# Gated attention: the state update on GpSimd, loads and stores on SyncE

### What is the reference?

```python
B, H, S, D = q.shape                      # 4, 8, 768, 48
f = 1.0 / (1.0 + np.exp(-f_logit))
state = np.zeros((B, H, D, D))
for t in range(S):
    state = f[:, :, t, :, None] * state + np.einsum('bhd,bhe->bhde', k[:, :, t], v[:, :, t])
    y[:, :, t] = np.einsum('bhd,bhde->bhe', q[:, :, t], state)
x = y.transpose(0, 2, 1, 3).reshape(B * S, H * D)     # 3072 x 384
# logits = x @ w_gate; each of 8 experts takes its 384 best tokens
# out[mask] = relu(x[mask] @ w1[e]) @ w2[e]
# h = x @ w_in; result = (h * cos(h)) @ w_out
```

### What was edited?

GpSimd computes the state and its decay, in SBUF, from a copy `u` that ScalarE makes of the product in PSUM; VectorE does neither. SyncE issues the loads of v, which ScalarE issued, and the stores of y, five chunks behind. Loads of the first chunks are ordered z, q and k, v by need, and the weight pieces 0 to 2 come with the pieces 3 to 5. k is scaled ahead of q. The filler is gone, and the last chunk's own part goes to a PSUM bank of its own, ahead of the turn of y.

```diff
-    FILL = 1
+    FILL = 0
+    STORE_LAG = 5
...
+        u = sb("u", [P, NP, D], where=big)
...
+        py_last = ps[:, 0, :]
...
# SyncE
+                if first:
+                    load_z(0, 0, DP)
+                    load_qk(0, 0, DP)
+                    load_z(1, 1, DP)
+                    load_v(0, 0)
+                    load_qk(1, 1, DP)
+                    load_z(2, 2, DP)
+                    sp.wait_ge(pads_set, 1)
...
+                    load_v(1, 1)
+                    load_qk(2, 2, DP)
+                    load_v(2, 2)
+
+                for c in range(SLOTS if first else 0, NC):
                     n = bi * NC + c
                     s = c % SLOTS
...
+                    sp.wait_ge(f_done, n - SLOTS + 1)
+                    load_z(n, s, D)
+                    sp.wait_ge(qt_done, n - SLOTS + 1)
+                    load_qk(n, s, D)
+                    if not first or c > SLOTS:
+                        sp.wait_ge(y_done, n - SLOTS)
+                        load_v(n - 1, (c - 1) % SLOTS)
+                    if not first or c >= STORE_LAG:
+                        store_y(n - STORE_LAG, (c - STORE_LAG) % 2)
+                    if first:
+                        load_piece(n - SLOTS, c - SLOTS)
+                    else:
                         sp.wait_ge(w_first_hi, n - NC + 1)
+                    load_piece(n, c)
...
# GpSimd
                 nc.gpsimd.tensor_copy(total[:, n % NC], after[:, :, 0]).then_inc(total_kept, 1)
+                if n % NC:
+                    b, c = n // NC, n % NC - 1
+                    pool.wait_ge(u_copied, b * (NC - 1) + c + 1)
+                    if c == 0:
+                        i = nc.gpsimd.tensor_copy(state[:], u[:])
+                    else:
+                        pool.wait_ge(sdec_done, b * (NC - 1) + c)
+                        i = nc.gpsimd.tensor_tensor(state[:], u[:], sdec[:, c % 2], ALU.add)
+                    i.then_inc(state_done, 1)
+                    pool.wait_ge(state_done, b * (NC - 1) + c + 1)
+                    pool.wait_ge(total_kept, n + 1)
+                    pool.wait_ge(y_done, b * NC + c)
+                    nc.gpsimd.tensor_tensor(sdec[:, 1 - c % 2], state[:], total[:, n % NC, :, None].to_broadcast([P, NP, D]), ALU.mult).then_inc(sdec_done, 1)
                 if n == 3:
                     route_constants()
                 if n == 5:
                     levels()
                 if n == 7:
                     coarse_constants()
                 if n == 9:
                     next_constants()
...
# ScalarE
-                act.wait_ge(y_copied, n + 1)
-                act.dma_start(x_dram[bass.ds(n * P, P), :], y[:, c % 2, :]).then_inc(y_stored[c % 2], 16)
...
-                    if not last or c < NC - 2:
-
-                        act.dma_start(vin[:, (c + 2) % SLOTS], values(n + 2)).then_inc(v_loaded[(c + 2) % SLOTS], 16)
                     if c < NC - 1:
                         act.wait_ge(ks_turned, bi * (NC - 1) + c + 1)
-                        if older:
-                            act.wait_ge(u_done, bi * (NC - 1) + c)
                         nc.scalar.copy(ks[:].rearrange("p h d -> p (h d)"), pt).then_inc(ks_done, 1)
                     if older:
                         y_over(bi if c > 0 else bi - 1, (c - 1) % NC, n - 1)
+                    if c < NC - 1:
+                        act.wait_ge(u_done, bi * (NC - 1) + c + 1)
+                        if older:
+                            act.wait_ge(state_done, bi * (NC - 1) + c)
+                        nc.scalar.copy(u[:], pu).then_inc(u_copied, 1)
...
# VectorE
+                nc.vector.tensor_tensor(kt[:, c % 2, :, :], zqk[:, c % SLOTS, 2], after[:, :, 1:C + 1], ALU.mult).then_inc(kt_done, 1)
                 nc.vector.tensor_tensor(qt[:, c % 2, :, :], zqk[:, c % SLOTS, 1], b[:, :, 1:C + 1], ALU.mult).then_inc(qt_done, 1)
-                nc.vector.tensor_tensor(kt[:, c % 2, :, :], zqk[:, c % SLOTS, 2], after[:, :, 1:C + 1], ALU.mult).then_inc(kt_done, 1)
...
-                        if c > 0:
-                            dve.wait_ge(sdec_done, bi * (NC - 1) + c)
                         decays(n + 1, (c + 1) % NC)
...
-                    if c < NC - 1:
-                        dve.wait_ge(u_done, bi * (NC - 1) + c + 1)
-                        if c == 0:
-                            i = nc.vector.tensor_copy(state[:], pu)
-                        else:
-                            dve.wait_ge(sdec_done, bi * (NC - 1) + c)
-                            i = nc.vector.tensor_tensor(state[:], pu, sdec[:, s], ALU.add)
-                        i.then_inc(state_done, 1)
-                        dve.wait_ge(state_done, bi * (NC - 1) + c + 1)
-                        nc.vector.tensor_tensor(sdec[:, 1 - s], state[:], after[:, :, 0:1].to_broadcast([P, NP, D]), ALU.mult).then_inc(sdec_done, 1)
...
# TensorE
                     if last and c == NC - 1:
                         earlier(n - 1, c - 1, None)
+                        pe.wait_ge(least_set, 1)
+                        nc.tensor.transpose(pt[0:1, 0:P], least[:, 0:1], ident[:]).then_inc(least_turned, 1)
+                        pe.wait_ge(v_loaded[(NC - 1) % SLOTS], B * (16 * NC // SLOTS))
+                        inside(n, NC - 1, True)
...
-                    if older:
-                        for i in range(FILL):
-                            nc.tensor.matmul(pt[:, 0:P], ident[:], ident[:], start=True, stop=True)
                     if c < NC - 1:
 
                         pe.wait_ge(v_loaded[c % SLOTS], bi * (16 * NC // SLOTS) + 16 * (c // SLOTS + 1))
                         if older:
-                            pe.wait_ge(state_done, bi * (NC - 1) + c)
+                            pe.wait_ge(u_copied, bi * (NC - 1) + c)
```

More of the change, by code:

```diff
@@ L276, in build @@
         u_done = sem("u_done")
+        u_copied = sem("u_copied")
         state_done = sem("state_done")
@@ L522, in body, with load_z, load_qk, load_v @@
             def body(bi, first, last):
-                for c in range(NC):
+                def load_z(n, s, rows):
+                    for a in range(2):
+                        sp.dma_start(zqk[DP * a:DP * a + rows, s, 0], chunk(n, a, rows)[:, 0]).then_inc(z_loaded[s], 16)
+                def load_qk(n, s, rows):
+                    for a in range(2):
+                        sp.dma_start(zqk[DP * a:DP * a + rows, s, 1:3], chunk(n, a, rows)[:, 1:3]).then_inc(qk_loaded[s], 16)
+                def load_v(n, s):
+                    sp.dma_start(vin[:, s], values(n)).then_inc(v_loaded[s], 16)
@@ new lines, in store_y, with load_piece @@
+                def store_y(n, s):
+                    sp.wait_ge(y_copied, n + 1)
+                    sp.dma_start(x_dram[bass.ds(n * P, P), :], y[:, s, :]).then_inc(y_stored[s], 16)
+                def load_piece(n, c):
+                    sp.dma_start(w_raw[:, piece(n)], wfirst_dram[:, piece(n)]).then_inc(w_stream[c], 16)
+                if first:
[6 more added lines that the diff above has]
+                    sp.wait_ge(pads_set, 1)
+                    for a in range(2):
+                        sp.dma_start(back[DP * a:DP * a + D, :, 2 * D:2 * D + E], wg_dram.rearrange("(j a d) e -> a d j e", a=2, d=D)[a]).then_inc(wg_loaded, 16)
+                    load_v(1, 1)
+                    load_qk(2, 2, DP)
+                    load_v(2, 2)
@@ L543, in body @@
-                    if first and c < 2:
-                        sp.dma_start(vin[:, s], values(n)).then_inc(v_loaded[s], 16)
-                    if not first:
-                        sp.wait_ge(w_first_hi, n - NC + 1)
-                    sp.dma_start(w_raw[:, piece(n)], wfirst_dram[:, piece(n)]).then_inc(w_stream[c], 16)
+                    sp.wait_ge(f_done, n - SLOTS + 1)
+                    load_z(n, s, D)
+                    sp.wait_ge(qt_done, n - SLOTS + 1)
+                    load_qk(n, s, D)
@@ new lines, in body @@
+                    if not first or c > SLOTS:
[6 more added lines that the diff above has]
+                    else:
+                        sp.wait_ge(w_first_hi, n - NC + 1)
+                    load_piece(n, c)
+                if last:
+                    sp.wait_ge(y_done, NT - SLOTS)
+                    load_v(NT - 1, (NT - 1) % SLOTS)
+                    for n in range(NT - STORE_LAG, NT):
+                        store_y(n, n % 2)
@@ L715, in tanh, with yT_over @@
                 nc.scalar.activation(f_tokens, z, ACT.Copy, bias=0.5, scale=0.5).then_inc(f_done, 1)
-            def yT_over(n):
+            def yT_over(n, final=False):
                 act.wait_ge(y_done, n + 1)
-                nc.scalar.copy(yT[:].rearrange("p a t -> p (a t)"), py).then_inc(yT_copied, 1)
+                nc.scalar.copy(yT[:].rearrange("p a t -> p (a t)"), py_last if final else py).then_inc(yT_copied, 1)
             def y_over(bi, c, n):
@@ L781, in body @@
                 if last:
-                    yT_over(n)
+                    yT_over(n, True)
```

(40 more changed lines are left out.)

### Where does the old version spend its time?

One profiled execution on the slowest core, in us unless ns is written; L12 is line 12 of the kernel. 1 busy time (PEld: TensorE's weight loads), 2 busy tenths in 40 slices (PEclk: granted clock), 3 DMA queues, 4 the chain that ended last, 5 costly groups with the idle time before them and its releaser, 6 DMA issues.

```text
span 857.0 us, 15447 instructions
## 1 busy us (share of the span) xinstructions
PE 793.5 (93%) x5602; PEld 769.1 (90%) x5602; DVE 495.5 (58%) x992; ACT 464.6 (54%) x864; POOL 98.9 (12%) x161
## 2 busy tenths in 40 slices
PE   4988989577699999999999999999999999999995
PEld 4877778476699999999999999999999999999995
DVE  6999999677425642662555266245516634661662
ACT  3666665444626932872494277249417733852542
POOL 1343001000210111002010201200020120001001
PEclk9999999768799999999999999999999999999998
DMA  8987788930174434171444327143422724160000
GB/s 220 269 239 210 231 228 270 220 63 0 34 171 148 88 79 140 46 148 55 147 73 75 127 73 147 55 147 53 94 91 111 138 62 149 31 116 28 1 1 28
DMA packets 27798, 98.64 MB, mean 115 GB/s; under 512 B 4400, under 2 KB 7472, under 8 KB 25840
## 3 DMA queue, kind: packets, MB, share of 16 engines
q0 software_dynamic: 8480, 40.90, 22.5%
q1 hardware_dynamic: 12656, 46.75, 17.4%
q10 hardware_dynamic: 6624, 10.49, 4.6%
HBM read 88.68 MB, written 9.44 MB: 114 GB/s over the span
## 4 chain that ended last, share of the span: by engine, by line
PE 76%; DVE 7%; ACT 1%; issue 1%; POOL 0%; DVEq 0%; ACTq 0%
PE ps L1401 23%; PE ps L1403 23%; PE ps L1402 23%; PE ps L1326 2%; PE ps L1396 1%; PE ps L1408 1%; DVE junk L1084 1%; DVE after L938 1%; ACT junk L824 1%; DVE b L942 0%; DVE ohl L1163 0%; DVE junk L1063 0%; PE ps L1226 0%; PE ps L1246 0%; DVE at L977 0%
## 5 line engine op out<-in xcount | busy, mean ns | idle before, releaser
L1401 PE MATMUL ps<-m_hi,w_hi 128*128 128x384 f32 x384 | 130.6, 340 | 0.2 <-DVE m_lo L1188 0.2
L1403 PE MATMUL ps<-w_hi,h_lo 128*128 128x384 f32 x384 | 129.7, 338 | 0.0
L1402 PE MATMUL ps<-w_lo,h_hi 128*128 128x384 f32 x384 | 129.3, 337 | 0.0
L1402 PE MATMUL ps<-m_lo,w_hi 128*128 128x384 f32 x384 | 129.0, 336 | 0.0
L1401 PE MATMUL ps<-w_hi,h_hi 128*128 128x384 f32 x384 | 128.9, 336 | 0.0
L1403 PE MATMUL ps<-m_hi,w_lo 128*128 128x384 f32 x384 | 128.9, 336 | 0.0
L1175 DVE SCALAR_TENSOR_TENSOR h_lo<-ps,h_hi 128x384 fp32r<-128x384 f32 x64 | 35.7, 557 | 151.6 <-ACT h_hi L850 151.6
L850 ACT ACTIVATE h_hi<-ps 128x384 fp32r<-128x384 f32 x64 | 31.5, 492 | 145.2 <-PE ps L1403 145.2
L1195 DVE TENSOR_TENSOR h_lo<-turn,h_hi 128x384 fp32r<-128x384 f32 x128 | 70.9, 554 | 57.6 <-ACT h_hi L873 57.6
L883 ACT ACTIVATE turn<-ps,quarter 128x384 f32<-128x384 f32 x128 | 73.8, 577 | 45.8 <-PE ps L1403 45.7
L877 ACT ACTIVATE turn<-turn 128x384 f32<-128x384 f32 x128 | 67.5, 528 | 42.4 <-DVE turn L1205 42.4
(11 more groups left out here) (238 smaller groups left out, 1521.9 us busy)
## 6 DMA issues: line engine op xcount, KB each, us to landing
w_lo<-in_w_dram POOLq DMA_DIRECT2D x16, 1536.0 KB, 11.2
w_raw<-in_w_dram SPq DMA_DIRECT2D x14, 1536.0 KB, 7.0
zqk<-in_zqk_dram SPq DMA_DIRECT2D x42, 192.0 KB, 3.5
w_raw<-in_wfirst_dram SPq DMA_DIRECT2D x24, 256.0 KB, 4.0
w_lo<-in_wfirst_dram POOLq DMA_DIRECT2D x2, 3072.0 KB, 19.3
vin<-in_vpad_dram ACTq DMA_DIRECT2D x22, 256.0 KB, 4.0
x_rows<-y ACTq DMA_DIRECT2D x24, 192.0 KB, 3.4
zqk<-in_zqk_dram SPq DMA_DIRECT2D x42, 96.0 KB, 3.1
```

What stands on the lines that cost most here:

```text
L1401: nc.tensor.matmul(out, w[0], x[0], start=first, stop=False)
L1402: nc.tensor.matmul(out, w[0], x[1], start=False, stop=False)
L1403: return nc.tensor.matmul(out, w[1], x[0], start=False, stop=last)
```

### How long did it take before?

| | |
|---|---|
| median of 3 runs | 861.73 us (860.83 to 863.19) |
| profiled execution: its time, its span | 858.76 us, 857.0 us |
| granted TensorE clock, mean over the span | 0.971 |
| TensorE, VectorE, ScalarE, GpSimd busy, whole span | 93%, 58%, 54%, 12% |
| 100 to 120 us: TensorE, VectorE, ScalarE, GpSimd busy | 17.39, 18.91, 12.69, 0.75 us |
| 100 to 120 us: granted clock, DMA share, GB/s | 1.00, 0.77, 214 |
| 20 to 40 us: DMA share, GB/s | 1.05, 265 |

### What was predicted before the run?

VectorE was taken to pace the attention at 5.97 us a chunk, falling to about 5.4 by a chain averaged with TensorE. Shorter chunks -11, constants +7, start and end -4 summed to -8: 853.5 us, range 846 to 861.

### Faster or slower?

The edit hardly moved the run time (-0.48%).

The changed kernel takes 856.45 us (median of 7 runs, 854.62 to 860.67), the kernel before 861.73 us (7 runs, 860.83 to 863.48). The ratio is 0.9952, with a 95% interval of 0.9935 to 0.9969. The medians are 5.3 us apart; the ratio puts the gain at 4.1 us (2.7 to 5.6). The profiled executions lie closer together (spans of 855.0 and 857.0 us), since the profiled one of before, at 858.76 us, was quicker than any of its seven runs.

A forecast was written before the change was run, and what follows sets the result against it.

The forecast's parts named there:

- The constants on GpSimd: Attention stage: search constants start some 4.5 us later, VectorE waits for the total behind them; 5.5 plus 1 to 2, +7 us.
- The spacing: Attention chunks: the chain over ScalarE's u, tanh and f, averaged with TensorE's time, gives about 5.4 us a chunk, from 5.97.
- its listed terms, 1.7, 2.65 and 1.2: Chain in us: f about 1.7 behind u, two scans and a reciprocal 2.65, two masks 1.2; about 5.7 claimed.
- TensorE's 5.17: TensorE per chunk: 5.97 us less 0.80, for the lost filler (about 0.38) and its wait for masked scores (0.42).
- VectorE, put at 5.04 us a chunk: VectorE per chunk: 5.97 us less 0.93, for state add (0.35), decay (0.36) and the gap before the scan (0.22).
- The gain over the stage: Attention stage: shorter chunks, about 5.4 us each, over some 22 chunks; -11 us.
- Start and end: Start: loads by need, no weight pieces among the first, about -2.5 us; end: last chunk's inner product early, no filler, -1.5.

### Why was the prediction right?

The kernel was forecast at 853.5 us, 8.2 us faster, in a range of 846 to 861; it took 856.45, 5.3 us faster by the medians. The direction and the two large mechanisms held: shorter chunks, and a price for the constants on GpSimd. Two gains of the sum were too large, that over the stage (-11, measured -7.9) and that at the end (-1.5, measured -0.2).

**The main cause.** VectorE set the pace of the attention, with scans 5.8 to 6.0 us apart, and the change takes the state add and its decay off it. Scans in an undisturbed stretch then come 5.4 us apart. With these two operations put back on VectorE, and the loads, the stores, the filler and the last chunk as changed, they come 5.97 us apart again and the kernel took 861.73 us, a ratio of 1.0006 (0.9983 to 1.003) to the kernel before: by the medians the gain is gone. The same move loses more than half of what it could bring, because GpSimd now does the state, waits for it, and only then builds its search constants, while VectorE's next scan waits for a total that stands behind them. With the constants dealt out three steps per chunk the kernel took 849.80 us, 6.65 us less than as changed, and the attention ended 6.69 us earlier.

The traces divide the gain otherwise than the medians do. At the end of the attention the changed kernel leads by 3.4 us, and the one with state and decay back on VectorE still by 2.8, nearly all of it from the earlier start. There the move of the state is worth 7.4 us with the constants dealt out (152.95 against 145.60), but only 0.7 as it was made (152.95 against 152.29). The shorter chunk and the price of the constants are shown; how the 5.3 us divide between the move and the start is not settled.

**The constants on GpSimd, forecast at +7.** The forecast was that the state comes ahead of the constants in GpSimd's list, so that they start 4.5 us later in the chunk and VectorE waits for the total behind them. This held: 6.7 us of the attention, of which the large block of chunk 9 takes 5.6 (from chunk 10 to chunk 14 27.31 us, and 21.74 with the constants dealt out) and the two smaller ones 1.3 (34.12 against 32.84 from chunk 4 to 10). What I hadn't seen is how the large block costs that much. VectorE waits 4.3 us for the total. TensorE idles 4.9 us behind it, and then its next two groups run at a granted clock of 0.50 to 0.52 and take 3.76 us in place of 2.03. The Trainium skill, in TensorE: Matmul & The Clock Gate, section "What's actually happening", says that the array's clock is throttled by default and that activity releases it; the trace agrees, at 0.50 behind the idle time and 1.00 afterwards. So a stall of the pacing engine costs more than its own length when TensorE's clock falls behind it. No run parts the two shares, but the places fit: the scan right behind the wait comes 4.0 us late (9.38 us behind the one before, against 5.41 with the constants dealt out), and the other 1.6 come in the three chunks behind it.

**The spacing, forecast as 5.4 us by a chain.** ScalarE copies u, then computes tanh and f for the chunk after next, and VectorE's scans wait for f. I forecast that this chain takes about 5.7 us against one period (its listed terms, 1.7, 2.65 and 1.2, add up to 5.55), which averages with TensorE's 5.17 to 5.4. That held. With GpSimd's two operations cut to a quarter of the columns, qt was as short as before the change (0.71 us on average), yet the spacings were 5.09 and 5.71 in turn, 5.40 on average, and VectorE idled for f in every second chunk. With u copied behind f the spacing was 5.2, close to the 5.17 reckoned for TensorE, though some scans still waited for f. What the forecast missed is that VectorE, put at 5.04 us a chunk, has its qt slowed from 0.68 to 1.09 us by GpSimd and is itself full at 5.4. That both limits fall on the same 5.4 is luck.

**The gain over the stage, forecast at -11: the mis-sized term.** From the scan of chunk 2 to that of chunk 23 the kernel before took 122.66 us (18.42 to 141.08), 5.84 per chunk, and the kernel with the constants dealt out 114.80 (16.36 to 131.16), 5.47 per chunk: 7.9 us and not 11. The step that failed took one chunk for all of them. (Some 22 times the difference of 5.97 and 5.4 would even be 12.5, not the 11 of the sum.) The chosen chunk took 5.97 us, but others take 5.79; the last chunk of each batch computes no state and takes 5.1 to 5.2 before and 5.0 after, so it gains next to nothing; and near the start of each batch (chunks 8, 14 and 20) the scan waits for f after the change as well, with 5.8 to 6.0 us against 6.1 before.

**Start and end, forecast at -2.5 and -1.5.** In the trace the scan of chunk 2 comes 2.0 us earlier, near the forecast. The end gains 0.2: from the last scan to the first maximum over the logits 14.44 us (137.85 to 152.29) against 14.63 (141.08 to 155.71). In the changed kernel the last chunk's inner product comes early, but the turn of the y before it now stands between it and the product with the state. From the last scores on, this part takes 8.81 us (143.48 to 152.29) against 9.39 (146.32 to 155.71), which is 0.6 less; 0.4 of it is lost ahead of them, where TensorE waits for qt, slowed from 0.68 to 1.08 us. Of start and end together the medians show nothing, as the kernel with the state back on VectorE says, at 861.73 us; whether they are real in runs without a profile stays open, because the search behind the attention varies by about as much as they bring.

By the traces the sum is then -2.0 - 7.9 + 6.6 - 0.2 = -3.5 at the end of the attention (3.4 read off). The medians say -5.3. The rest lies in the stages behind, which the change doesn't touch and whose length differs between executions. So part of what brought the measured time near the forecast of -8 is no term of the sum: the attention alone was forecast to gain more than twice what its trace shows.

### What carries over to other kernels?

When work is moved to an engine that stands at 12%, look at what already stands in its list and who waits for it: here one block of constants, nearly harmless while the engine only kept totals (VectorE waited 0.56 us behind it), came to stand between a late input and a result that the pacing engine needs, and dealing it out in small steps took the kernel from 856.45 to 849.80 us and so more than doubled the gain. Size a term over a loop by the time from its first to its last turn, not by one chosen turn; a batch's first and last chunks had other limits. Where two chains end within 0.1 us of each other, shorten one of them in an experiment before naming the cause, since the trace shows no idle time for either: here f ended at 104.96, and the scan behind it and behind qt began at 105.00.

### What did the hardware show that I had not expected?

GpSimd slows VectorE where VectorE reads two operands from SBUF. The lines view of VectorE from 84 to 145 us, first of the changed kernel, then with u copied behind f, where GpSimd works under the scans (columns: operation, shapes, count, busy us, mean ns, idle before):

```profile
L1021 DVE TENSOR_TENSOR at<-ps,causal 128x512 f32<-128x512 f32 x23 | 14.6, 676 | 1.2 <-PE ps L1306 1.2
...
L995 DVE TENSOR_TENSOR qt<-zqk,b 128x512 f32<-128x512 f32 x11 | 10.8, 984 | 0.0
```

```profile
L995 DVE TENSOR_TENSOR qt<-zqk,b 128x512 f32<-128x512 f32 x12 | 8.2, 684 | 0.0
```

Two rows of the changed kernel's timeline show one case each, a mask with an operand in PSUM and an add of GpSimd's:

```profile
92.65 1.05 POOL L692 TENSOR_TENSOR state<-u,sdec 128x192 f32<-128x192 f32 x1 [2.41 <-ACT u L818]
...
124.17 1.26 DVE L1021 TENSOR_TENSOR at<-ps,causal 128x512 f32<-128x512 f32 x2
```

The same qt takes 984 ns on average where it mostly runs against GpSimd's add and decay, 684 where it doesn't. The masks `at`, with one operand in PSUM, hardly ever run beside these two, so their mean of 676 ns says little; but the pair that does, at 124.17, beside an add that starts at 124.74, takes 1.26 us as the others do. The Trainium skill, GPSIMD Engine Reference, section "Specifications", says that the two engines share SBUF interfaces and get in each other's way when VectorE has two SBUF inputs; the trace agrees, by 0.3 us on average. GpSimd suffers as well: its decay took 0.51 us under a scan and 0.83 where it begins beside qt. In most of these pairs it is the one that begins second that is slowed: where the add starts at 92.65, beside a kt under way since 92.56, kt keeps its 0.68 us and the add takes 1.05, against 0.60 under a scan.

The clock during the search differs between executions. The turns of `Vx`, 120 in each kernel, by the lines view of TensorE from 150 to 240 us, in the kernel before and with state and decay back on VectorE:

```profile
L1326 PE MATMUL ps<-ident,Vx 128*128 128x128 f32 x120 | 18.1, 317 | 2.9 <-DVE Vx L1037 2.9
```

```profile
L1355 PE MATMUL ps<-ident,Vx 128*128 128x128 f32 x120 | 19.9, 339 | 2.5 <-DVE Vx L1063 2.5
```

TensorE works in short bursts there, at a granted clock between 0.50 and 1.00 from one 5 us stretch to the next. The stage took 71.7 us in one trace and 73.9 in the other. That is 2.2 us, nearly half of what the change brings, and it is why the end of the attention, read from the trace, tells such kernels apart better than one total time does. With one trace of each kernel it isn't shown how much of this is chance and how much belongs to the kernel.
